# w_out's product: x added by VectorE on the way out of PSUM instead of by identity matmuls on TensorE

### What does this kernel compute?

```python
def _attn_ref(q, k, v):                      # x, per batch
    q_s = np.exp(q - q.max(-1));  q_s = q_s / (q_s.sum(-1) + 1e-9)
    k_s = np.exp(k - k.max(2));   k_s = k_s / (k_s.sum(2) + 1e-9)
    kv = einsum('bhsd,bhse->bhde', k_s, v)
    return einsum('bhsd,bhde->bhse', q_s, kv)

def _moe_ref(x, w_in, g_ln, w_sg, b_sg, w_out):
    h = gelu(x @ w_in)
    u, v = halves of h
    v_n = (v - mean(v)) / np.sqrt(var(v) + 1e-6) * g_ln
    v_s = einsum('ts,bsd->btd', w_sg, v_n) + b_sg
    return x + (u * v_s) @ w_out             # the change acts here

def _moe2_ref(x, U, V, w_ch1, w_ch2):
    u = x + (x.T @ U @ V).T
    return u + np.maximum(u @ w_ch1, 0) @ w_ch2
```

### What does the change do?

`y_t` no longer begins with the identity matmuls. GpSimd writes xT_sum = xT_hi + xT_lo (in the place of xT_lo), once all of u's half has been computed. `y_t_out` moves from ScalarE to VectorE and writes us = PSUM + xT_sum. On TensorE, q's second pair is transposed behind w_out's first tile instead of behind the second; `kmax_T` of the second group comes two steps later and `kmax_B` behind the second tile. `q_sum` adds its epsilon by a second reduction over two elements instead of a scalar_tensor_tensor. On ScalarE and VectorE the order of kv_h, kv_inv, kv_l, qT_h, qT_l, g_l3 and q_max changes as shown.

```diff
@@ y_t, TensorE
-                for part in (xT_hi, xT_lo):
-                    for h in range(2):
-                        mm(feat_bank(slot, h)[:, 0:HALF], identr[:, :], part[:, m, h * HALF:(h + 1) * HALF],
-                           start=(part is xT_hi), stop=False)
...
-                    if m == 1 and kk == 1 and n is not None:
+                    if m == 1 and kk == 3 and n is not None:
                         kmax_T(n, 1)
-                    if m == 1 and kk == 3 and n is not None:
-                        kmax_B(n, 1)
...
-                                 False, kk == KT - 1)
+                                 kk == 0, kk == KT - 1)
@@ batch, TensorE
                 y_t(b, 0)
+                if not last:
+                    qT(n, 1, (qTl_ready.sem, qTl_ready.done(n, 0)))
                 y_t(b, 1, n)
                 if not last:
-                    qT(n, 1, (qTl_ready.sem, qTl_ready.done(n, 0)))
+                    kmax_B(n, 1)
                 y_t(b, 2)
@@ ScalarE
-            def y_t_out(b, m, first):
-                act.wait_ge(yt_done.sem, yt_done.done(b, m))
-                if not first:
-                    act.wait_ge(st_u[m], b * 32)
-                copy(halves(us[:, m]), feat(YT_SLOT[m])).then_inc(yt_ready.sem, 1)
...
@@ batch, ScalarE
                     v_4(n, 1)
+                    kv_h(n, 0)
                 g_h(b, 1)
...
-                    kv_h(n, 0)
-                g_h(b, 2)
-                if not last:
                     kv_h(n, 1)
                     v_hi_(n, 2)
+                g_h(b, 2)
+                if not last:
+                    qT_h(n, 0)
...
                 g_h(b, 3)
                 if not last:
-                    qT_h(n, 0)
                     v_hi_(n, 3)
+                    qT_h(n, 1)
...
@@ GpSimd
+            def x_sum(b, m):
+                pool.wait_ge(u_done.sem, u_done.done(b, 3))
+                nc.gpsimd.tensor_tensor(xT_sum[:, m, 0:S], xT_hi[:, m, 0:S].bitcast(F32), xT_lo[:, m, 0:S].bitcast(F32),
+                                        ALU.add).then_inc(xs_ready.sem, 1)
@@ batch, GpSimd
-                for m in range(3):
-                    g_l(b, m)
+                g_l(b, 0)
+                g_l(b, 1)
+                x_sum(b, 0)
+                g_l(b, 2)
+                if not last:
+                    v_lo_(n, 2)
+                x_sum(b, 1)
+                if not last:
+                    v_lo_(n, 3)
+                x_sum(b, 2)
+                x_sum(b, 3)
...
                 if not last:
-                    v_lo_(n, 2)
-                    v_lo_(n, 3)
+                    q_sub(n, 2)
                     k_lo_(n, 2)
-                    q_sub(n, 2)
                     q_sub(n, 3)
@@ q_sum, VectorE
-                ve.scalar_tensor_tensor(out=qsume[:, p], in0=qsum[:, p], scalar=EPS_SM, in1=qsum[:, p], op0=ALU.add,
-                                        op1=ALU.max).then_inc(qsume_ready.sem, 1)
+                ve.tensor_reduce(qsume[:, p % 2], qsum[:, p % 2], AX.X, ALU.add).then_inc(qsume_ready.sem, 1)
@@ VectorE
+            def y_t_out(b, m, first):
+                dve.wait_ge(yt_done.sem, yt_done.done(b, m))
+                dve.wait_ge(xs_ready.sem, xs_ready.done(b, m))
...
+                ve.tensor_tensor(halves(us[:, m]), feat(YT_SLOT[m]), halves(xT_sum[:, m, 0:S]), ALU.add
+                                 ).then_inc(yt_ready.sem, 1)
@@ batch, VectorE
                     kv_inv(n, 0)
+                    kv_l(n, 0)
+                    kv_inv(n, 1)
                     k_max(n, 2)
                 gate(b, 2)
                 if not last:
-                    kv_l(n, 0)
-                    kv_inv(n, 1)
+                    kv_l(n, 1)
...
                 gate(b, 3)
                 if not last:
-                    kv_l(n, 1)
+                    qT_l(n, 0)
                 g_l3(b)
...
                 if not last:
                     k_max(n, 3)
-                    qT_l(n, 0)
+                y_t_out(b, 0, first)
+                if not last:
                     k_colmax(n, 1)
...
+                    qT_l(n, 1)
+                    q_max(n, 2)
                     k_sub(n, 2)
                     k_sub(n, 3)
-                    q_max(n, 2)
-                    qT_l(n, 1)
+                y_t_out(b, 1, first)
+                if not last:
                     q_max(n, 3)
                     q_sum(n, 2)
+                else:
+                    ub0_l()
+                y_t_out(b, 2, first)
+                y_t_out(b, 3, first)
+                if not last:
                     q_sum(n, 3)
                     kv_inv(n, 2)
+                y_l(b, 0)
+                if not last:
                     kv_l(n, 2)
```

More of the change, by code:

```diff
@@ L178, in fused_block @@
         ident, _ = place("ident", [P, P])
-        identr, _ = place("identr", [P, P], F32R)
         minus_half, _ = place("minus_half", [P, 1])
@@ L186, in fused_block @@
         qmax, _ = place("qmax", [P, PAIRS, TT * 2])
-        qsum, _ = place("qsum", [P, PAIRS, TT * 2])
-        qsume, _ = place("qsume", [P, PAIRS, TT * 2])
+        qsum, _ = place("qsum", [P, 2, TT * 2, 2])
+        qsume, _ = place("qsume", [P, 2, TT * 2])
         qinv, _ = place("qinv", [P, PAIRS, TT * 2])
@@ L226, in fused_block @@
         xT_hi, _ = place("xT_hi", [P, KT, SXD], F32R)
-        xT_lo, _ = place("xT_lo", [P, KT, SXD], F32R)
+        xT_lo, o = place("xT_lo", [P, KT, SXD], F32R)
+        xT_sum, _ = place("xT_sum", [P, KT, SXD], F32, o)
         g_hi, g_at = place("g_hi", [P, KT, S], F32R)
@@ L356, in fused_block @@
         s_const = sem("s_const")
-        s_identr = sem("s_identr")
         s_zero = sem("s_zero")
@@ L397, in fused_block @@
         xl_ready = event("xl_ready", 4)
+        xs_ready = event("xs_ready", 4)
         v_done = event("v_done", 5)
@@ L1040, in batch @@
                 if first:
-                    pe.wait_ge(s_identr, 1)
                     pe.wait_ge(s_lo["wout"], KT)
@@ L1268, in _ @@
             act.wait_ge(s_const, 4)
-            copy(identr[:, :], ident[:, :]).then_inc(s_identr, 1)
             def wsg_f(js):
@@ L1346, in small_weights @@
             def small_weights():
-                act.wait_ge(s_zero, 1)
+                act.wait_ge(s_zero, 2)
                 act.wait_ge(ld_w["u"], 32)
@@ L1457, in batch @@
                 else:
-                    kv_h(n, 0)
+                    kv_h(n, 1)
+                    v_hi_(n, 2)
                 g_h(b, 2)
                 if not last:
-                    kv_h(n, 1)
-                    v_hi_(n, 2)
+                    qT_h(n, 0)
                 else:
@@ L1466, in batch @@
                 if not last:
-                    qT_h(n, 0)
                     v_hi_(n, 3)
+                    qT_h(n, 1)
                 if first:
                     small_weights()
-                y_t_out(b, 0, first)
                 if last:
                     ub0_h()
-                if first:
-                    act.wait_ge(s_lo["u"], 1)
                 if not last:
                     k_exp(n, 2)
-                y_t_out(b, 1, first)
-                if not last:
-                    qT_h(n, 1)
                     k_exp(n, 3)
                     q_exp(n, 2)
[L1483 to L1486, removed]
                     v_4(n, 2)
@@ L1489, in batch @@
                     q_exp(n, 3)
-                y_t_out(b, 3, first)
+                y_h(b, 0)
                 if not last:
                     kv_h(n, 2)
-                y_h(b, 0)
                 if not last:
@@ L1886, in q_sum @@
                 dve.wait_ge(qexp_ready.sem, qexp_ready.done(b, p))
-                ve.tensor_reduce(qsum[:, p], per_head(qfull(b, p)), AX.X, ALU.add).then_inc(qsum_ready.sem, 1)
+                ve.tensor_reduce(qsum[:, p % 2, :, 0], per_head(qfull(b, p)), AX.X, ALU.add).then_inc(qsum_ready.sem, 1)
                 dve.wait_ge(qsum_ready.sem, qsum_ready.done(b, p))
-                ve.scalar_tensor_tensor(out=qsume[:, p], in0=qsum[:, p], scalar=EPS_SM, in1=qsum[:, p], op0=ALU.add,
-                                        op1=ALU.max).then_inc(qsume_ready.sem, 1)
+                ve.tensor_reduce(qsume[:, p % 2], qsum[:, p % 2], AX.X, ALU.add).then_inc(qsume_ready.sem, 1)
                 dve.wait_ge(qsume_ready.sem, qsume_ready.done(b, p))
-                ve.reciprocal(qinv[:, p], qsume[:, p]).then_inc(qinv_ready.sem, 1)
+                ve.reciprocal(qinv[:, p], qsume[:, p % 2]).then_inc(qinv_ready.sem, 1)
             def sub(o, a, hi):
@@ L1972, in gate @@
                                         op0=ALU.mult, op1=ALU.mult).then_inc(gf_ready.sem, 1)
+            def y_t_out(b, m, first):
+                dve.wait_ge(yt_done.sem, yt_done.done(b, m))
+                dve.wait_ge(xs_ready.sem, xs_ready.done(b, m))
+                if not first:
+                    dve.wait_ge(st_u[m], b * 32)
+                elif m == 1:
+                    dve.wait_ge(s_lo["u"], 1)
+                    dve.wait_ge(s_lo["v"], 1)
```

(17 more changed lines are left out.)

### What did one profiled run look like?

How to read it: one execution, slowest core, us unless ns; L and a number is a source line. 1 busy time by engine, 2 the same in 40 slices (tenths; PEclk the granted TensorE clock), 3 DMA queues, 4 the chain that set the end, 5 groups by cost and what they waited for, 6 DMA issues and landing times.

```text
span 1416.0 us, 20571 instructions
## 1 busy us (share of the span) xinstructions
PE 1375.5 (97%) x7545; PEld 1205.9 (85%) x7545; DVE 941.8 (67%) x1497; ACT 676.9 (48%) x1124; POOL 695.1 (49%) x504
## 2 busy tenths in 40 slices
PE   5999999999999999999999999999999999999997
PEld 4898989999999989897888888888888888888886
DVE  7777979797878788763345656755675555755554
ACT  5656565655655556543344334443354333543332
POOL 6584646364554727332573445634465355733320
PEclk9999999999999999999999999999999999999999
DMA  8523131313132232033333212241211510112111
GB/s 191 127 47 99 38 95 35 87 44 84 53 75 70 61 83 56 34 90 108 120 89 124 85 31 60 60 149 60 60 52 38 179 59 31 60 55 94 60 45 59
DMA packets 202558, 107.87 MB, mean 76 GB/s; under 512 B 138560, under 2 KB 179648, under 8 KB 201472
## 3 DMA queue, kind: packets, MB, share of 16 engines
q1 hardware_dynamic: 198464, 106.06, 26.4%
q10 hardware_dynamic: 4032, 0.98, 0.4%
HBM read 88.12 MB, written 18.87 MB: 76 GB/s over the span
## 4 chain that ended last, share of the span: by engine, by line
PE 85%; DVE 6%; POOL 3%; SPq 3%; DMA 1%; ACT 1%; issue 1%; DVEq 0%
PE psum L749 17%; PE psum L995 9%; PE psum L997 9%; PE psum L996 9%; PE psum L929 7%; PE psum L932 7%; PE psum L931 7%; PE psum L737 3%; PE psum L739 3%; PE psum L738 3%; SPq L481 1%; DVE y_lo L1895 1%; SPq L487 1%; PE psum L724 1%; DMA q_full<-in_q 1%; PE psum L789 1%
## 5 line engine op out<-in xcount | busy, mean ns | idle before, releaser
L1620 POOL TENSOR_TENSOR w_lo<-w_full,w_hi 128x768 fp32r<-128x768 f32 (+1 forms) x72 | 177.3, 2465 | 160.6 <-ACT w_hi L1178 159.9
L2110 DVE TENSOR_TENSOR r_buf<-psum,r_buf 128x512 f32<-128x512 f32 x260 | 178.7, 689 | 79.9 <-PE psum L997 72.8
L995 PE MATMUL psum<-hid_hi,w_hi 128*128 128x512 f32 x576 | 225.6, 392 | 0.2 <-DVE hid_lo L2082 0.2
L997 PE MATMUL psum<-hid_hi,w_lo 128*128 128x512 f32 x576 | 224.5, 390 | 0.0
L996 PE MATMUL psum<-hid_lo,w_hi 128*128 128x512 f32 x576 | 224.3, 389 | 0.0
L1178 ACT ACTIVATE hid_full<-psum 128x512 f32<-128x512 f32 x128 | 76.6, 598 | 232.1 <-PE psum L932 232.1
L929 PE MATMUL psum<-ub_hi,w_hi 128*128 128x512 f32 x448 | 176.3, 394 | 0.0
L932 PE MATMUL psum<-ub_hi,w_lo 128*128 128x512 f32 x448 | 174.6, 390 | 0.0
L931 PE MATMUL psum<-ub_lo,w_hi 128*128 128x512 f32 x448 | 174.5, 389 | 0.0
L1405 ACT ACTIVATE hid_hi<-hid_full 128x512 fp32r<-128x512 f32 x128 | 79.6, 630 | 145.4 <-DVE hid_full L2100 118.2
L2082 DVE SCALAR_TENSOR_TENSOR hid_lo<-hid_full,hid_hi 128x512 fp32r<-128x512 f32 x128 | 91.9, 718 | 58.3 <-ACT hid_hi L1405 58.2
(11 more groups left out here) (174 smaller groups left out, 3371.2 us busy)
## 6 DMA issues: line engine op xcount, KB each, us to landing
w_full<-in_moe_w_ch SPq DMA_DIRECT2D x40, 512.0 KB, 3.6
w_full<-in_moe_w_ch SPq DMA_DIRECT2D x40, 256.0 KB, 2.7
v_full<-in_v SPq DMA_DIRECT2D x64, 128.0 KB, 2.7
u_scratch<-us SPq DMA_DIRECT2D x32, 256.0 KB, 2.0
r_buf<-u_scratch SPq DMA_DIRECT2D x16, 512.0 KB, 9.0
out_dram<-obuf SPq DMA_DIRECT2D x8, 1024.0 KB, 7.7
k_full<-in_k SPq DMA_DIRECT2D x62, 128.0 KB, 2.7
q_full<-in_q SPq DMA_DIRECT2D x60, 128.0 KB, 2.6
```

The source lines that it names most:

```text
L995: mm(o, w2_hi[:, s, r, wc], hid_hi[:, s, r, ch], start=(fresh and r == 0), stop=False)
L997: last = mm(o, w2_lo[:, s, r, wc], hid_hi[:, s, r, ch], start=False, stop=(full and r == 1))
L1620: return nc.gpsimd.tensor_tensor(o, a, hi.bitcast(F32), ALU.subtract)
L2110: ve.tensor_tensor(r[:, n, ch, :], psum[:, n, :], r[:, n, ch, :], ALU.add).then_inc(e_ready.sem, 1)
```

### How long did it take before?

| | |
|---|---|
| time, median of 3 runs | 1419.31 us |
| profiled execution: its time / its span | 1417.81 us / 1416.0 us |
| PE (TensorE) busy | 1375.5 us, 97% |
| DVE (VectorE) busy | 941.8 us, 67% |
| ACT (ScalarE) busy | 676.9 us, 48% |
| POOL (GpSimd) busy | 695.1 us, 49% |
| chain that ended last, by engine | PE 85%, DVE 6%, POOL 3%, SPq 3% |
| granted TensorE clock, mean | 0.996 |

### Faster or slower?

Run time stayed within half a per cent, down by 0.16%.

The changed kernel takes 1416.87 us (median of 12 runs, 1415.87 to 1418.30), the kernel before 1419.13 us in the same comparison (12 runs). The ratio is 0.9984, 95% interval 0.9976 to 0.9992: about 2.3 us faster, where 17.0 us of matmuls were taken off the engine that sets the end.

What follows compares the result with a forecast made beforehand. TensorE was taken as the bound. Of 2.1 us a batch spared, 1.0 and 0.4 us lost left 0.7 for seven batches, 4.9 us, plus about 2 us in the last: 7 to 8 us faster, 1411.5 us, range 1404 to 1419.

Steps and rivals of the forecast that it cites:

- 0.53 us for four identity matmuls, 17.0 us in all: On TensorE, removing four identity matmuls a tile spares 0.53 us, 2.1 us a batch, 17.0 us in all, as the ceiling.
- I expect these to fit: On GpSimd, four added sums a batch, about 1.43 us each, were expected to fit where it was idle or waiting.
- g_lo 0.5 us later, about 1.0 us lost in the first tile: The last g_lo, wanted 0.53 us earlier, comes 0.5 us later; about 1.0 of the 2.1 us a batch is lost.
- 0.4 us more in the chain behind it: VectorE's additions in the chain ending in q_mul and q's transposes were to lose 0.4 us more a batch.
- 0.7 us a batch for seven batches: Gain left after both losses in each of seven batches: 0.7 us, 4.9 us together.
- About 2 us of the last batch: Gain of about 2 us in the last batch, which has no next one to prepare.
- The rival: VectorE's chain delays y's transposes and q_mul 3.2 us a batch against 2.1 saved: 9 us slower, 1428 us; slower: 0.13.

### Why the prediction missed

The prediction said 1411.5 us, range 1404 to 1419, with a clear gain of 7 to 8 us. Measured: 1416.87 us, a gain of 2.3 us. The sign was right and the time lies in the range, but the gain is a third of the forecast.

**The main cause.** GpSimd's four sums of x a batch, priced at nothing, took back most of the gain that was forecast. With them left out the changed kernel took 1410.64 us, 5.1 us less by the ratios to the kernel before. That this lies so close to the forecast is in part luck: neither the new q_sum nor the earlier start, both below, was in its sum.

In the middle batches the place is w_out's first tile. The change spares TensorE 2.12 us of identity matmuls a batch. The first tile, from its first matmul by g_hi to its last pair by g_lo, went from 2.92 to 4.75 us, 1.83 us of new waits for g. Up to y's transposes 0.27 us more were lost. The period, from gating to gating of the next batch, fell from 75.64 to 75.52 us. Three things make the 1.83:

- 0.55 us were there without any added work: with the identity matmuls taken out alone (1412.73 us) the tile took 3.47 us. The identity matmuls had covered the wait for VectorE's last g_lo.
- 0.68 us come from one sum of x on GpSimd, placed ahead of the third g_lo. VectorE's multiplication for g's tile 2 (in gate(2)), which reads two operands in SBUF, took 1.55 us beside it and 0.76 us once the sum stood behind g_lo; the tile became 0.68 us shorter and the kernel took 1410.78 us.
- The remaining 0.6 us are a remainder, not measured alone. They go with kv_l and kv_inv moved ahead of gate(2): against the batch's first gating the k_max in front of it began 0.81 us later than before. With all four sums left out the tile still took 3.96 us, 0.49 more than with the matmuls taken out alone. With the old order, and qT_l behind g_l3, the tile was 0.93 us shorter (1413.54 us), but there the multiplication also began ahead of the sum and took 1.01 us, and 0.60 us were lost at q's transposes. How much of the order could be won back isn't settled.

That VectorE's list ahead of the tile sets the pace was also shown without taking work out: with one reduction of 1.3 us moved from ahead of gate(2) to behind the tile's last g_lo, the period fell from 75.52 to 74.64 us and the kernel took 1412.35 us.

**The terms, one by one.**

- "0.53 us for four identity matmuls, 17.0 us in all": right. It is the ceiling, and it was reached nowhere.
- "I expect these to fit", of GpSimd's four sums, which put their cost at nothing: this is the step that failed. They fit into GpSimd's idle time, but idle time is not all they take. Without them the period is 0.82 us shorter and the first batch 3.1 us, 7.7 us up to the last batch, where 1.4 us are lost again: 1410.64 us. They hold up VectorE's instructions with two inputs in SBUF, and in the first batch the third g_lo stood behind a sum: TensorE waited 2.72 us for it, where it had waited 0.83 us.
- "g_lo 0.5 us later, about 1.0 us lost in the first tile": the place and the mechanism were right, the size was not. The last g_lo was done 1.3 us later against the batch's first gating. With the first sum of x behind the third g_lo it was done 0.6 us later, so most of the error is the multiplication beside the sum. The work named for the delay was also misread: kv_l and kv_inv stood ahead of this g_lo before as well; new there is qT_l alone (0.88 us), and it ran while VectorE would have waited for ScalarE's g_hi.
- "0.4 us more in the chain behind it": measured about 0.27 us. In the middle batches VectorE's additions did little harm; TensorE's wait for q's last transposes even fell from 0.41 to 0.20 us. In the first batch the third tile waited 1.10 us for the first addition, in the changed kernel and also without the sums.
- "0.7 us a batch for seven batches": 0.1 us in the middle ones, and the first batch lost 3.5 us (18.91 to 22.38 us from w_out's first matmul to y's first transpose). The first batch was priced as if it were like the others, though GpSimd has w_out's low part to make there. Without the sums it still took 19.26 us, 0.35 more than before with the matmuls gone.
- "About 2 us of the last batch": from w_out's first matmul to y's first transpose 0.8 us (18.27 to 17.45), and 0.5 us ahead of it. In this execution the granted clock was 0.50 (1.2 GHz) from 628.4 to 631.8 us, in the second tile of the last batch, after waits of 1.22 and 0.38 us in the first; before it was 1.00 there. With the old q_sum put back, which does not run in the last batch, the clock stayed at 1.00 and the stretch took 15.92 us. So the lower clock cost 1.5 us, and at the full one the last batch gives 2.9 us.
- The new q_sum had no term. With the old one put back the changed kernel took 1417.89 us against 1417.84 for the kernel before: no gain at all. The measured 2.3 us are no more than what this side change is worth.

**The sum, by two profiles.** The span fell by 1.3 us: the first gating began 2.7 us earlier, the first batch gave 3.5 us back, the six batches that follow gained 0.7 us together, the last 1.35 us. The 2.7 us were not foreseen. Other kernels here began their first gating between 73.9 and 75.5 us, against 76.8 before and 74.1 after, so part of it is the spread of single executions; with the old q_sum put back it began at 75.4 us. In this stretch the granted clock was 0.50 for 6.8 us before and for 3.4 us after; but with the first sum of x moved it was never lowered, and the first gating began at 74.0 us, as after the change. How much of the 2.7 us belongs to the change is left open, and no run shows what decides when the clock falls.

**The rival** named in the prediction, VectorE's additions in the chain behind the tile making the kernel slower, did not come about: that chain lost 0.27 us a batch, not 3.2.

**The port.** The Trainium skill, page "SBUF — State Buffer", section "Who interferes with whom", says that a VectorE instruction with two SBUF inputs contends with a GpSimd instruction that reads SBUF. It calls the ports that the two engines share an exclusive lock. This case's traces agree: the multiplication began at 323.16, beside a sum of x that ended at 324.10, so 0.94 us of it lay beside the sum; it took 1.55 us, 0.79 more than the 0.76 that it took with GpSimd idle. The additions out of PSUM, with one SBUF input, kept their 0.75 us.

### What carries over to other kernels?

Before matmuls are taken from an engine that is busy throughout, look at how early its next input is ready: here g_lo was ready 0.12 us ahead of its use, and the matmuls taken out ahead of it were the time that VectorE needed. When a change brings others along, time each by itself: here a small rewrite on VectorE was worth as much as the whole measured gain. Work for GpSimd isn't free because GpSimd is idle: look at what VectorE does with two inputs in SBUF at that moment, and at what stands behind it in GpSimd's own list. Price the first batch by itself.

### What did the runs show of the hardware?

- An instruction on 128x10 elements with both inputs in SBUF took 765 ns in the mean in the batches before and 174 ns as a reduction; the gate's multiplication, 0.76 us alone, took up to 1.96 us beside GpSimd's work in the changed kernel. The time stands in the profile as busy time of VectorE, not as a wait, so no view names what ended it.
- The wait was not removed by rewriting the instruction that showed it: with the small operation out of the way the next one with two inputs in SBUF took it over in large part (988 to 1392 ns; 1170 ns with the old operation back, 1255 ns with the new one but no sums of x).
- It goes the other way too: a sum of x took 1.43 us beside gate(2) and 1.95 us where VectorE's g_lo and multiplication ran beside it.
